# First MLP in one raw tile of 1 chunk, a tile of 2 and seven of 3, with two chunks' attention inside the first tile

## The chip, the cores and the metric
The kernel runs on 1 core of one Trainium2 chip. The metric is device time in microseconds (us) of the whole kernel, the median of 3 runs. A profile of one further execution stands beside it.

## What is computed
A gated linear attention feeds two MLPs. Per batch (4) and head (8), with head dimension 48 and 768 positions:

```python
for t in range(S):
    cur = np.einsum('bhd,bhe->bhde', u[None] * kt, vt)
    y[:, :, t] = np.einsum('bhd,bhde->bhe', rt, state + cur)
    state = wt[:, :, :, None] * state + np.einsum('bhd,bhe->bhde', kt, vt)
```

The 3072 tokens of y, 384 wide, go through two MLPs of 384 -> 2048 -> 384. The gate of the first is `h` where h >= 1, 0 where h <= -1 and `(h + 1)**2 / 4` between; that of the second is `h * sigmoid(1.702 * h)`. All arrays are fp32.

## The kernel before
**Chunks, tiles, steps.** Attention is done in 24 chunks of 128 tokens, 6 to a batch. The MLPs are done in tiles of 1 to 3 chunks; `FIRST_SIZES` lists the tiles of the first MLP, and the second has 8 tiles of 3. A tile has 16 steps, one for each slice of 128 of the 2048 hidden features; step s of the program is step f = s mod 16 of tile s div 16. In step s TensorE does `up(s)` (hidden slice into a bank of `hid`), then whatever attention is due, then `down(s-2)` (accumulation into `acc`). In the first MLP ScalarE makes Relu and Square of the hidden slice (L619, L621), and VectorE the min and max that end the gate (L789, here called gate s).

**Raw and split tiles.** The first `RAW_TILES` tiles are raw: they multiply the fp32 weights `w_raw` and fp32 x as they are (L971, L997). All others use three products of rounded halves (L976, L1001): `w_hi` is a rounded copy of a weight slot, made by ScalarE (`split_hi`, L559), `w_lo` is the rest, made in place of `w_raw` by VectorE (L767, even slots) or GpSimd (L455, odd ones). In the profile `w_lo` is named w_raw_r. The low half of slot n has to wait until `down` of slot n in the last raw tile has read `w_raw`, and a split tile needs it at step f = n of the first such tile. The activations are halved as well: `g_hi` by ScalarE (L602), `g_lo` by VectorE (L799).

**Where the order comes from.** Each engine walks the same steps, in the same loop, and each has its own queue in program order. `FINISH[c]` is the step at which TensorE finishes chunk c; the other stages are placed by it. `between(c, share)` is a step that lies that share of the way from `FINISH[c-1]` to `FINISH[c]`. The stages that matter below are these:
- VectorE: `suffixes(c)` (a scan over the decays, L691; needs the load of chunk c) at `between(c-1, 0.56)`; `scores` and `diagonal` (a_sb L727, diag_y L719) at `between(c, 0.75)`; `queries(c)` (prod L704, r_dec L712) at `FINISH[c-1]`; `result` (L737) one step after `FINISH[c]`, `result_lo` (L743) and `next_state` (L757, L760) two steps after. They stand ahead of the step's own g_lo and gate.
- ScalarE: one step after the finish and behind that step's gate, `result_hi` (L595), `products_hi` (rk_hi, L581) and `take_range` (two squares, L571 and L575); one step after `between(c, 0.19)`, `natural_keys` (k_nat, L586).
- GpSimd: `keys` (k_dec, L464), `products` (L475, L478), `products_lo` (rk_lo, L484), the checks (L492, L502) and its half of the w_lo.
- TensorE: transposes (L906) at `between(c, 0.19)`, scores (L927) and diagonal (L913, L914) at `between(c, 0.56)`, `finish` (L942, L948, L958) at `FINISH[c]`. `up(s)` waits for gate s-2; `scores(c)` waits for k_nat and the state of chunk c-1, and the first `up` of a tile waits for the x of all its chunks.
- The load queue (SyncE) issues the 16 weight slots with the first inputs among them, then, step by step, `load_v`, `load_rkw(c)` (inputs r, k, decay of chunk c), and the small moves of x (`move_last_pair`).

When each weight slot is rounded is set by two functions: the high half of slot n at step `4 + n * 27 // 16`, the low half at step `(raws - 1) * 16 + 4 + n * 3 // 2`.

The rest of the program (a general attention and a plain second pass, run only if a range check fails) takes no part here.

Of the kernel before, what the change touches and what calls it, by code (L numbers as in the profile page):

```python
# [14 lines left out]
CPT = 3  # L15
# [6 lines left out]
FS = FF // P  # L22
# [25 lines left out]
        return self.index * FS + f  # L48


FIRST_SIZES = (1, 1, 2, 2) + (CPT,) * 6
RAW_TILES = 2


def main_tiles():
    tiles, first = [], 0
    for n in FIRST_SIZES:
        tiles.append(Tile(len(tiles), 0, first, n, len(tiles) < RAW_TILES, True))
        first += n
# [7 lines left out]

FINISH = [-1, 8, 17, 25, 33, 41] + [FS * t + f for t in range(RAW_TILES + 1, len(FIRST_SIZES) - 1) for f in (1, 6, 11)]  # L70


def between(c, share):

    return FINISH[c - 1] + round(share * (FINISH[c] - FINISH[c - 1]))


def by_step(*stages):

    due = {}  # L80
    for name, step, chunks in stages:
        for c in chunks:
            due.setdefault(step(c), []).append((name, c))
    return due
# [23 lines left out]
def build(nc, rkw_in, v_in, u_in, weights_in, out):  # L108
# [3 lines left out]
    with ExitStack() as ctx:  # L112
# [66 lines left out]
        def program(chunked):  # L179
# [19 lines left out]

            def slot_hi_at(n):  # L200

                return 4 + n * 27 // FS if chunked else n - CPT

            def slot_lo_at(n):

# [7 lines left out]
            for n in range(FS):  # L213
                hi_slots.setdefault(slot_hi_at(n), []).append(n)
                lo_slots.setdefault(slot_lo_at(n), []).append(n)
                hi_slots.setdefault(second_slot_at(n), []).append(FS + n)
                lo_slots.setdefault(second_slot_at(n), []).append(FS + n)
# [112 lines left out]
            with nc.Block() as block:  # L330
                @block.sync
                def _(sp):
# [49 lines left out]
                    def load_x(t):  # L382
# [15 lines left out]
                        for k in range(CPT):  # L398
                            sp.dma_start(x_in[:, :, k * C:(k + 1) * C], x2_dram[t.first + k]).then_inc(x_loaded, 16)

                    due = by_step(("v", lambda c: FINISH[c - 2] + 1, range(2, CHUNKS)),
                                  ("move", lambda c: FINISH[c] + 2, range(1, CHUNKS)),
                                  ("rkw", lambda c: between(c - 2, 0.56), range(3, CHUNKS)))
# [45 lines left out]
                def _(pool):  # L449
# [45 lines left out]
                    def check_result(c):  # L495

                        wait(pool, x_new_ready, c + 1)
                        if tile_of[c].raw:
# [5 lines left out]

                    due = by_step(("products", lambda c: FINISH[c - 1], range(2, CHUNKS)),
                                  ("products_lo", lambda c: FINISH[c - 1] + 1, range(1, CHUNKS)),
                                  ("check", lambda c: FINISH[c] + (5 if c < RAW_TILES else 2), range(0, CHUNKS)),
                                  ("range", lambda c: FINISH[c - 1] + 2, range(1, CHUNKS)),
# [739 lines left out]
```

## Time and profile before

| | us |
|---|---|
| median of 3 runs | 959.69 (959.15 to 959.87) |
| the profiled execution, device time | 958.98 |
| its span in the profile | 954.6 |
| TensorE matmul busy | 930.2 (97%) |
| VectorE busy | 519.3 (54%) |
| ScalarE busy | 455.6 (48%) |
| GpSimd busy | 199.5 (21%) |

The span runs from the first to the last recorded instruction; the device time of the same execution is 4.4 us more. TensorE's clock was granted in full (0.998) in this execution.

### The profile page before, as it was taken

The page shows a single profiled execution, that of the slowest core. Times are in us where ns is not written, and L with a number is a line of the kernel's source. Part 1 is how long each engine was busy: PE and PEld are TensorE (multiplying, and loading weights), DVE is VectorE, ACT ScalarE, POOL GpSimd, SP SyncE. Part 2 cuts the span into 40 slices and gives each one's busy share as a digit, 9 for nine tenths or more (in the row PEclk, how much of TensorE's full clock was granted, in tenths as well). Part 3 has the DMA queues.
Part 4 walks back from the last instruction along what each step waited for, and adds up shares of the span by engine and source line. Part 5 has one row for each costly group of instructions (what it writes and reads, how often), then busy time and mean ns, then how long its engine had stood idle before and what let it go on. Part 6 is the DMA issues. An engine that isn't in the chain of part 4 may idle for free.

```text
span 954.6 us, 17206 instructions
## 1 busy us (share of the span) xinstructions
PE 930.2 (97%) x6530; PEld 906.0 (95%) x6530; DVE 519.3 (54%) x848; ACT 455.6 (48%) x945; POOL 199.5 (21%) x173
## 2 busy tenths in 40 slices
PE   5999999999999999999999999999999999999996
PEld 4899899999999999999999999999999999999996
DVE  5577868676566665676536763434334343434332
ACT  2666565654555556555457743333343333333332
POOL 5346534333233333332201310000000000000000
PEclk9999999999999999999999999999999999999999
DMA  6722232222211322321005420101010101010000
GB/s 235 288 69 92 64 92 81 95 87 73 85 61 60 93 74 71 105 68 53 5 5 165 124 77 1 50 1 50 1 50 1 51 1 50 1 50 1 25 1 28
DMA packets 37720, 61.69 MB, mean 65 GB/s; under 512 B 3136, under 2 KB 26368, under 8 KB 37632
## 3 DMA queue, kind: packets, MB, share of 16 engines
q1 hardware_dynamic: 37568, 60.51, 19.8%
q8 instruction: 53, 0.87, 0.4%
q14 instruction: 35, 0.29, 0.1%
q10 hardware_dynamic: 64, 0.02, 0.0%
HBM read 48.82 MB, written 9.44 MB: 61 GB/s over the span
## 4 chain that ended last, share of the span: by engine, by line
PE 94%; ACT 2%; DVE 1%; issue 1%; POOL 1%; DMA 1%; SPq 0%; DVEq 0%; ACTq 0%; POOLq 0%
PE acc L1001 40%; PE hid L976 40%; PE att L948 3%; PE att L927 3%; PE att L942 2%; PE hid L971 2%; PE acc L997 2%; PE att L913 1%; PE att L958 1%; PE att L906 1%; PE att L914 1%; DMA rkw<-in_rkw 0%; DVE g_lo L799 0%; ACT act_c L619 0%; ACT w_hi L559 0%
## 5 line engine op out<-in xcount | busy, mean ns | idle before, releaser
L976 PE MATMUL hid<-x_r,w_hi 128*128 128x384 f32 (+1 forms) x1536 | 377.1, 328 | 0.2 <-DVE act_r L789 0.2
L976 PEld LDWEIGHTS hid<-x_r,w_hi 128*128 128x128 f32 x1536 | 272.5, 188 | 0.5 <-issue 0.5
L1001 PE MATMUL acc<-g_hi,w_hi 128*128 128x384 f32 (+1 forms) x768 | 255.4, 333 | 2.5 <-DVE g_lo L799 2.5
L1001 PE MATMUL acc<-g_lo,w_hi 128*128 128x384 f32 (+1 forms) x768 | 251.9, 328 | 0.0
L1001 PE MATMUL acc<-g_hi,w_raw_r 128*128 128x384 f32 (+1 forms) x768 | 251.9, 328 | 0.0
L976 PE MATMUL hid<-x_r,w_raw_r 128*128 128x384 f32 (+1 forms) x768 | 251.8, 328 | 0.0
L799 DVE TENSOR_TENSOR g_lo<-act_r,g_hi 128x384 fp32r<-128x384 f32 (+1 forms) x256 | 165.7, 647 | 90.2 <-ACT g_hi L602 89.8
L602 ACT ACTIVATE g_hi<-act_r 128x384 fp32r<-128x384 f32 (+1 forms) x256 | 130.5, 510 | 139.4 <-DVE act_r L793 73.0
L793 DVE TENSOR_TENSOR act_r<-hid,act_r 128x384 f32<-128x384 f32 x128 | 71.4, 558 | 163.7 <-ACT act_r L624 163.6
L619 ACT ACTIVATE act_c<-hid,one_half 128x384 f32<-128x384 f32 (+2 forms) x160 | 82.1, 513 | 147.3 <-PE hid L976 120.2
L1001 PEld LDWEIGHTS acc<-g_hi,w_hi 128*128 128x128 f32 x768 | 144.4, 188 | 5.8 <-DVE g_lo L799 3.3
L624 ACT ACTIVATE act_r<-hid 128x384 f32<-128x384 f32 x128 | 63.0, 492 | 179.0 <-PE hid L976 179.0
L789 DVE SCALAR_TENSOR_TENSOR act_r<-act_c,hid 128x384 f32<-128x384 f32 (+2 forms) x160 | 75.5, 472 | 133.6 <-ACT act_c L621 132.7
L1001 PEld LDWEIGHTS acc<-g_lo,w_hi 128*128 128x128 f32 x768 | 144.5, 188 | 0.8
L976 PEld LDWEIGHTS hid<-x_r,w_raw_r 128*128 128x128 f32 x768 | 144.6, 188 | 0.0
L1001 PEld LDWEIGHTS acc<-g_hi,w_raw_r 128*128 128x128 f32 x768 | 144.5, 188 | 0.0
L621 ACT ACTIVATE act_c<-act_c 128x384 f32<-128x384 f32 (+2 forms) x160 | 73.6, 460 | 5.0
L475 POOL TENSOR_TENSOR rkw<-rkw 128x512 f32<-128x512 f32 x22 | 30.9, 1405 | 143.5 <-DVE r_dec L712 143.5
L484 POOL TENSOR_TENSOR rk_lo<-rkw,rk_hi 128x512 fp32r<-128x512 f32 x22 | 29.6, 1343 | 77.8 <-ACT rk_hi L581 77.8
L464 POOL TENSOR_TENSOR k_dec<-rkw,suffix 128x512 f32<-128x512 f32 x24 | 34.5, 1437 | 52.1 <-DVE suffix L691 50.6
L455 POOL TENSOR_TENSOR w_raw_r<-w_raw,w_hi 128x768 fp32r<-128x768 f32 x16 | 30.5, 1906 | 61.3 <-ACT w_hi L559 61.3
L691 DVE TENSOR_TENSOR_SCAN suffix<-rkw,restart 128x516 f32<-128x516 f32 x24 | 30.9, 1287 | 4.3 <-DMA rkw<-in_rkw 4.2
(84 smaller groups left out, 734.7 us busy)
## 6 DMA issues: line engine op xcount, KB each, us to landing
rkw<-in_rkw SPq DMA_DIRECT2D x23, 770.5 KB, 4.4
vv<-in_v SPq DMA_DIRECT2D x24, 512.0 KB, 4.0
w_raw<-in_weights SPq DMA_DIRECT2D x32, 384.0 KB, 4.2
x_scratch<-acc_out SPq DMA_DIRECT2D x24, 192.0 KB, 2.5
rkw<-x_scratch SPq DMA_DIRECT2D x24, 192.0 KB, 3.5
out<-acc_out SPq DMA_DIRECT2D x7, 576.0 KB, 3.3
x_r<-x_r SPq DMA_DIRECT2D x44, 48.0 KB, 2.2
out<-acc_out SPq DMA_DIRECT2D x3, 192.0 KB, 2.3
```

The lines of the kernel that those rows point to most:

```text
L464: nc.gpsimd.tensor_tensor(pairs(k_dec[c % 2][:, :]), pairs(part_k(c % 2)), after[:, :, 1:CW], ALU.mult).then_inc(k_dec_done, 1)
L475: nc.gpsimd.tensor_tensor(part_rk(c), part_r(b), part_k(b), ALU.mult).then_inc(rk_done, 1)
L602: nc.scalar.activation(g_hi[:, f % WR, 0:t.width], act_r[:, f % 2, 0:t.width], ACT.Copy).then_inc(g_hi_done, 1)
L619: nc.scalar.activation(to, h, ACT.Relu, bias=one_half[:, :], scale=0.5).then_inc(half_done, 1)
L621: nc.scalar.activation(to, to, ACT.Square).then_inc(square_done, 1)
L624: nc.scalar.activation(act_r[:, f % 2, :], h, ACT.Sigmoid, scale=1.702).then_inc(sigmoid_done, 1)
L691: nc.vector.tensor_tensor_scan(suffix[:, 1:1 + SCAN][:, ::-1], rkw[c % 2][:, 2 * NT + 1:2 * NT + 1 + SCAN][:, ::-1], restart[:, :, :].rear ...
L789: nc.vector.scalar_tensor_tensor(to, act_c[:, f % 2, 0:t.width], 1.0, h, ALU.min, ALU.max).then_inc(h_free, 1)
L793: nc.vector.tensor_tensor(act_r[:, f % 2, :], h, act_r[:, f % 2, :], ALU.mult).then_inc(h_free, 1)
L799: nc.vector.tensor_tensor(g_lo[:, f % WR, 0:t.width], act_r[:, f % 2, 0:t.width], g_hi[:, f % WR, 0:t.width].bitcast(F32), ALU.subtract).t ...
L976: last = nc.tensor.matmul(h, w, x[:, kc, part, 0:t.width], start=kc == 0 and n == 0, stop=kc == KC - 1 and n == 2)
L1001: last = nc.tensor.matmul(acc, w, g[:, f % WR, 0:t.width], start=f == 0 and n == 0, stop=f == FS - 1 and n == 2)
```

## The change
Three constants and one due time. The first MLP has 9 tiles in place of 10: one raw tile of 1 chunk, one split tile of 2, seven of 3. Chunks 1 and 2 finish at steps 5 and 12 (before: 8 and 17), chunks 3 to 5 at 17, 22 and 27 (before: 25, 33 and 41), chunks 6 to 8 at 33, 38 and 43 (before: 49, 54 and 59), and so on with 16 steps less. The high half of slot n is made at step 2 + n * 5 // 4 (slot 15 at step 20, before 29); the low half, by `raws`, at step 4 + n * 3 // 2 (slot 15 at step 26, before 42).

```diff
-FIRST_SIZES = (1, 1, 2, 2) + (CPT,) * 6
-RAW_TILES = 2
+FIRST_SIZES = (1, 2) + (CPT,) * 7
+RAW_TILES = 1
...
-FINISH = [-1, 8, 17, 25, 33, 41] + [FS * t + f for t in range(RAW_TILES + 1, len(FIRST_SIZES) - 1) for f in (1, 6, 11)]
+FINISH = [-1, 5, 12] + [FS * t + f for t in range(RAW_TILES, len(FIRST_SIZES) - 1) for f in (1, 6, 11)]
...
             def slot_hi_at(n):
 
-                return 4 + n * 27 // FS if chunked else n - CPT
+                return 2 + n * 5 // 4 if chunked else n - CPT
```

How it moves instructions, at three places. First, VectorE's queue in the first steps of the raw tile. L789 is the gate of a step, L691 and L697 are `suffixes(2)`, L727 and L719 are scores and diagonal of chunk 1, L704 and L712 `queries(2)`. Before:

```order
L789 SCALAR_TENSOR_TENSOR act_r<-act_c,hid 128x128 x4
L691 SCALAR_TENSOR_TENSOR suffix<-rkw,restart 128x516
L697 RECIPROCAL seed<-suffix 128x4
L789 SCALAR_TENSOR_TENSOR act_r<-act_c,hid 128x128 x2
L727 TENSOR_TENSOR a_sb<-att,before 128x512 x2
L719 TENSOR_TENSOR diag_y<-att,vv 128x512
L789 SCALAR_TENSOR_TENSOR act_r<-act_c,hid 128x128 x2
L704 SCALAR_TENSOR_TENSOR prod<-rkw,seed 128x516
```

and with the change:

```order
L789 SCALAR_TENSOR_TENSOR act_r<-act_c,hid 128x128 x2
L691 SCALAR_TENSOR_TENSOR suffix<-rkw,restart 128x516
L697 RECIPROCAL seed<-suffix 128x4
L789 SCALAR_TENSOR_TENSOR act_r<-act_c,hid 128x128
L727 TENSOR_TENSOR a_sb<-att,before 128x512 x2
L719 TENSOR_TENSOR diag_y<-att,vv 128x512
L789 SCALAR_TENSOR_TENSOR act_r<-act_c,hid 128x128 x2
L767 TENSOR_TENSOR w_raw_r<-w_raw,w_hi 128x768
L704 SCALAR_TENSOR_TENSOR prod<-rkw,seed 128x516
```

The scan of chunk 2 now has two gates ahead of it in place of four, and only one between it and the scores of chunk 1; the first w_lo (L767) stands here too.

Second, ScalarE's queue around the finish of the chunk ahead of the first split tile: chunk 2, with x_hi (L595), rk_hi (L581), the squares (L571, L575), w_hi (L559) and k_nat (L586) of chunk 3. With the change:

```order
L619 ACTIVATE act_c<-hid,one_half 128x128
L621 ACTIVATE act_c<-act_c 128x128
L595 ACTIVATE x_r<-x_new 128x4x128
L581 ACTIVATE rk_hi<-rkw 128x512
L571 ACTIVATE squares,range_new<-suffix 128x516
L575 ACTIVATE squares,range_new<-prod 128x516
L559 ACTIVATE w_hi<-w_raw 128x768
L586 ACTIVATE k_nat<-att 128x512
L619 ACTIVATE act_c<-hid,one_half 128x128
L621 ACTIVATE act_c<-act_c 128x128
L559 ACTIVATE w_hi<-w_raw 128x768
```

These are steps 13 and 14; the split tile begins at step 16. Before, the last chunk ahead of the first split tile was chunk 3, whose L595 stood at step 26, and that tile began at step 32.

Third, TensorE's queue at the end of the raw tile, with the change: the transposes of chunk 3 (L906), its scores and diagonal (L927, L913, L914), and the first rows of the split tile (L976).

```order
L906 MATMUL att<-ident,k_dec 128x128 x4
L997 MATMUL acc<-act_r,w_raw 128x128 x3
L971 MATMUL hid<-x,w_raw 128x128 x3
L997 MATMUL acc<-act_r,w_raw 128x128 x3
L971 MATMUL hid<-x,w_raw 128x128 x3
L927 MATMUL att<-r_dec,k_dec 128x128 x8
L913 MATMUL att<-rk_hi,ones_bd 128x512
L914 MATMUL att<-rk_lo,ones_bd 128x512
L997 MATMUL acc<-act_r,w_raw 128x128 x3
L976 MATMUL hid<-x_r,w_hi 128x256 x2
L976 MATMUL hid<-x_r,w_raw_r 128x256
```

Two steps of MLP work lie between the transposes of chunk 3 and its scores; before, chunk 2 had three there.

## Rows read from the trace of the kernel before
**Rows 1.** The page, part 1: busy us, share, instructions.
```profile
PE 930.2 (97%) x6530; PEld 906.0 (95%) x6530; DVE 519.3 (54%) x848; ACT 455.6 (48%) x945; POOL 199.5 (21%) x173
```
**Rows 2.** Windows: length, then busy us (instructions) by engine, PEclk, DMA share, GB/s.
```profile
20.00:140.00 120.00, 115.36 (x1110) 109.33 (x1110) 81.36 (x142) 74.53 (x186) 56.22 (x45) 1.00 0.36 124
...
80.00:100.00 20.00, 18.44 (x184) 17.41 (x185) 18.41 (x27) 9.98 (x26) 13.19 (x9) 1.00 0.29 90
...
140.00:200.00 60.00, 60.00 (x554) 57.22 (x554) 44.56 (x76) 35.28 (x83) 24.19 (x22) 1.00 0.31 100
200.00:560.00 360.00, 360.00 (x2584) 346.77 (x2583) 229.46 (x347) 203.32 (x401) 106.82 (x86) 1.00 0.25 77
```
**Rows 3.** The chain of waits: start, us, what; one half step of each tile width.
```profile
47.67 0.67 PE hid L971 x6
...
92.22 1.08 PE hid L976 x9
...
240.79 1.56 PE hid L976 x9
```
**Rows 4.** Waits of TensorE: us in total, times, longest.
```profile
PE acc L1001 <- DVE g_lo L799: 2.5, 3, 1.4
...
PE hid L971 <- DVE act_r L789: 1.8, 4, 0.7
```
**Rows 5.** Timelines of SyncE and VectorE: start, us, engine, line, what, idle before.
```profile
20.48 0.33 SPq L339 DMA_DIRECT2D rkw<-in_rkw  x1
...
28.60 1.23 DVE L691 TENSOR_TENSOR_SCAN suffix<-rkw,restart 128x516 f32<-128x516 f32 x1 [2.10 <-DMA rkw<-in_rkw]
...
29.96 0.26 DVE L789 SCALAR_TENSOR_TENSOR act_r<-act_c,hid 128x128 f32<-128x128 f32 x1
```
**Rows 6.** Timeline of TensorE and ScalarE in the first raw tile.
```profile
25.94 0.83 PE L971 MATMUL hid<-x,w_raw 128*128 128x128 f32 x6
26.70 1.16 PE L927 MATMUL att<-r_dec,k_dec 64*128 64x128 f32 x16
...
28.37 0.83 PE L997 MATMUL acc<-act_r,w_raw 128*128 128x128 f32 x6
...
23.97 0.58 ACT L586 ACTIVATE k_nat<-att 128x512 f32<-128x512 f32 x1
```
**Rows 7.** Chain of waits behind the finish of chunk 1.
```profile
38.68 0.61 ACT rk_hi L581
39.29 0.63 ACT squares L571 x2
...
40.73 0.73 ACT w_hi L559
...
41.96 0.83 ACT w_hi L559
42.79 0.48 ACT k_nat L586
```
**Rows 8.** Groups by line: count, busy us, mean ns: rounding of weights, a_sb.
```profile
L559 ACT ACTIVATE w_hi<-w_raw 128x768 fp32r<-128x768 f32 x32 | 26.6, 832 | 0.0
...
L727 DVE TENSOR_TENSOR a_sb<-att,before 128x512 f32<-128x512 f32 x48 | 30.8, 682 | 0.0
L767 DVE TENSOR_TENSOR w_raw_r<-w_raw,w_hi 128x768 fp32r<-128x768 f32 x16 | 19.0, 1186 | 1.5 <-ACT w_hi L559 1.5
...
L455 POOL TENSOR_TENSOR w_raw_r<-w_raw,w_hi 128x768 fp32r<-128x768 f32 x16 | 30.5, 1906 | 61.3 <-ACT w_hi L559 61.3
```
**Rows 9.** Windows: the second 2-chunk tile, three finishes, no rounding.
```profile
138.00:187.00 49.00, 49.00 (x487) 46.72 (x486) 36.48 (x65) 28.74 (x69) 20.65 (x18) 1.00 0.30 95
```
**Rows 10.** Timelines of VectorE, GpSimd and TensorE in the first 2-chunk tile.
```profile
95.41 1.38 DVE L799 TENSOR_TENSOR g_lo<-act_r,g_hi 128x256 fp32r<-128x256 f32 x1
...
95.17 1.34 POOL L502 TENSOR_TENSOR x_sum<-x_sum,x_new 128x512 bf16<-128x512 bf16 x1
...
96.84 0.39 PE L1001 MATMUL acc<-g_hi,w_hi 128*128 128x256 f32 x1 [1.39 <-DVE g_lo L799]
```

## The prediction
> **What bounds the kernel now.** I read the page's busy times first, then windows, the chain of waits, and TensorE's own waits. TensorE works for 930.2 of 954.6 us; VectorE and ScalarE are busy half of the time [rows 1]. From 140 us to 560 us, thus through the whole attended part that runs in tiles of 3 and the last tile of 2, TensorE never pauses [rows 2]. So the time is the sum of TensorE's instructions plus its idle stretches, and a change helps only by taking work from TensorE or pauses. Between 20 and 140 us it is busy for 115.36 of 120 us [rows 2], so 4.64 us of pauses lie there, nearly all of it waits for VectorE: four times for a gate in the raw tiles, three times for g_lo in the first tile of 2 [rows 4]. The rest of its idle time, before 20 us and at the tail, isn't touched.
>
> **The change, part by part.**
>
> *TensorE's work.* Half a step (`up` or `down`) takes 0.67 us in a raw tile of 1 chunk, 1.08 us in a split tile of 2, 1.56 us in one of 3 [rows 3], so a step is 1.34, 2.16 or 3.12 us. The 24 chunks stood in 2 raw tiles, 2 tiles of 2 and 6 of 3; now in 1, 1 and 7. Removed: 16 x 1.34 + 16 x 2.16 = 56.0 us. Added: 16 x 3.12 = 49.9 us. **Gain 6.1 us.** Per chunk, a wide tile is the cheapest. All of TensorE's attention work is the same. One store and one read of `acc` per tile go too, on other engines, where they hid.
>
> *What has to be paid.* VectorE, ScalarE and GpSimd have all their attention and rounding work left, and less TensorE time to do it in. Chunks 1 and 2, the beginning of chunk 3 and 12 of 16 high halves now fall into one tile of 16 short steps. I laid the new queues of each engine against the durations of the trace, step by step, from 19.1 us, where the first `up` starts as before. These are the places where TensorE comes out waiting.
>
> (a) *The scan of chunk 2.* It starts at 28.60 us when its input lands, and the gate behind it is made from 29.96 us to 30.2 us. The load was issued at 20.48 us, behind nine weight slots [rows 5], and the change leaves this part of the load queue alone. Before, the gate behind the scan was that of step 4, and TensorE had enough to do until then: at 26.70 us it was through `up(4)` and began the scores of chunk 1 (1.67 us with the diagonal, to 28.37) [rows 6]. Now the scan stands ahead of gate 2, so `up(4)` must wait for it, and the scores of chunk 1 come ahead of `up(4)`. TensorE is through with what it may do at 25.94 + 1.67 = 27.6 us, some 27.9 with (b); it goes on at about 30.3 us. **2.4 us.** It cannot go away unless the load comes earlier.
>
> (b) *k_nat of chunk 0.* ScalarE ends it at 24.55 us [rows 6], and the scores, now two steps earlier, are wanted at about 23.6 us (25.94 less three half steps and 0.3 us of small gaps). Moved ahead of a gate (0.6 us) it ends near 24.0 us. **0.4 us.**
>
> (c) *a_sb and diag_y of chunk 1.* Their 3 x 0.68 us (diag_y has the size of an a_sb) [rows 8] stand at step 3, ahead of gate 3 and right behind the late gate 2: 30.2 + about 1.8 (they overlap a little) + 0.25 = 32.25 us. `up(5)` could start at 31.8 us. **0.45 us.**
>
> (d) *ScalarE behind the finishes of chunks 1 and 2.* Before, rk_hi, squares, w_hi, another w_hi and k_nat, with two gates among them, filled ScalarE from 38.06 to 43.9 us [rows 7], and TensorE lost 0.95 us there and 0.4 us at each of the two next finishes, the 1.8 us of [rows 4]. Now: behind chunk 1 the gate of step 7 waits for the same chain, `up(9)` for that gate, and my count gives 0.85 us. Behind chunk 2 the distance to the next scores is 3 steps in place of 4 or 5, and these wait for k_nat, which has rk_hi, two squares and a w_hi (0.83 us, rows 8) ahead of it: TensorE through at 55.1 us, k_nat at 56.2: 1.2 us. **2.05 us**, 1.8 before. The x of chunk 2 lands about then too; the first tile of 2 wants it at 58.8 us and by my count it is there at 57.5 to 58.
>
> (e) *The first tile of 2.* Before it had two finishes with rounding around them and lost the 2.5 us at g_lo plus 0.2 [rows 4]. Now three finishes (17, 22, 27), but the high halves are done at step 20 and the low ones at 26, so two finishes have rounding beside them and the third hardly. The second tile of 2 had three finishes at just these places and no rounding: TensorE was busy for all of its 49 us with VectorE at 36.48 [rows 9]. I take 2.3 us, the old price less a little. Lower bound: 1.0 us, which the count gives when no instruction of VectorE is lengthened. Upper bound: three times the longest such wait before, 3 x 1.4 = 4.2 us [rows 4]. **2.3 us.**
>
> *What is hidden.* Loads of chunks from 3 on: each is issued 5 to 7 steps ahead of its scan; the second tile of 2 had them 5 ahead, and TensorE never waited there [rows 9]. High and low halves of the slots: slot n is needed at step 16 + n and its low half is due at step 4 + 1.5n, the last with 5 steps to spare. If this cover went, each late slot would cost about 1.2 to 1.9 us [rows 8]. From tile 2 on (step 32) everything stands as it stood from tile 4 on, and there TensorE never waited [rows 2].
>
> *The sum.* New pauses 2.4 + 0.4 + 0.45 + 2.05 + 2.3 = 7.6 us; old ones 4.64; 3.0 us more. Against the profiled execution: 958.98 - 6.1 + 3.0 = 955.9 us. That execution lay 0.7 us below the median of 959.69, so the median comes to **956.6 us**, 0.3% less.
>
> *A rule against it.* When GpSimd works on an x_sum from 95.17 to 96.51 us, VectorE's g_lo of 95.41 us takes 1.38 us in place of some 0.4, ends just behind it, and TensorE waits for 1.39 us [rows 10]. The Trainium skill (SBUF — State Buffer, section "Who interferes with whom") has it that a VectorE instruction with two SBUF inputs and a GpSimd instruction that reads SBUF want one port pair, held as an exclusive lock, so that the later one stands still until the other ends. The trace agrees in this place. By that rule the GpSimd work of the same amount in less time raises the share of such meetings; the sum above would then be nearer to its upper bound in (e), 958.5 us. It is the base of the rival "VectorE gives out" below, priced there from rows.
>
> **The rivals.**
>
> *The pauses don't grow (953.6 us).* The pauses stay at 4.6 us in all and the gain is 6.1 us. For it: two thirds of the idle time of VectorE and ScalarE. Against it: (a) is a landing time and alone brings 2.4 us; the old pauses would have to vanish at the same time. Chance 0.08.
>
> *The handover swallows the gain (959 us).* The chain from finish(2), over x_new, x_hi behind gate 13, x_lo, and a move of some 2.5 us, ends later than I count, since w_lo6 stands ahead of x_lo on VectorE, and GpSimd lengthens both. For it: only 4 steps lie between the finish and the tile, 2 of them behind the move's due time; before there were 7. Each meeting costs about 1 us [rows 10]; two of them there, and one more in each of (d) and (e), bring 2.4 us over my sum: 959.0 us. Chance 0.24.
>
> *VectorE gives out: slower (962 us).* In the first tile of 2 VectorE has the 36.48 us of [rows 9] plus four w_lo of 1.19 us, 41.2 us, in 34.6 us of MLP and some 13 us of attention on TensorE, 47.5 us. That fits. But if each of GpSimd's four w_lo (1.91 us, rows 8) stands in VectorE's way in full, it is 48.9 us, and half of the 12.5 us that VectorE was idle in [rows 9] is waiting that can't be filled, being between ScalarE's parts of one gate: 55 us, 7.6 us over TensorE's. With 5.3 us from (a) to (d): 12.9 us of pauses, 8.3 more than before, 959.7 - 6.1 + 8.3 = 961.9 us. It decides from the point where this tile costs over 8 us of pauses. For it: VectorE was busy for 18.41 of 20 us from 80 to 100 us [rows 2]. Against it: the tile before had nearly the same mix and lost 2.7 us. Chance 0.15.
>
> **The numbers.** Forecast as summed, 955 to 958: 0.53. A measurement can't tell less than about 0.2% (1.9 us) from no change. Faster by more is below 957.8: most of the forecast (0.49) and the first rival: 0.57. Within: the handover case and the rest: 0.27. Slower, over 961.6: VectorE, and one end of the handover: 0.16. The range goes from 953.9, a little over the full gain, to 961.3, the handover case with one of its kind more; what lies outside is most of the last rival and half of the first.
>
> **What would show it.** Right: TensorE idle for 7 to 8 us between 20 and about 110 us; a pause of over 2 us ended by gate 2 at 30.2 us, with the scan waiting for its load; a wait of the scores for k_nat at the raw tile's end; two or three waits for g_lo of about 1 us in the tile of 2; no pause from step 32; 1.56 us for each half step there. Wrong: TensorE waiting for a moved x at step 16 (handover); VectorE busy for over 19 of 20 us in the tile of 2 with pauses beyond 5 us (VectorE gives out); pauses in tiles of 3; or no pause at 28 us, when the load came earlier.

## The result, and the profile after

| | before | after |
|---|---|---|
| median, us | 959.56 (4 runs) | 953.25 (4 runs, 952.45 to 953.45) |
| profiled execution, device time | 958.98 | 953.11 |
| its span | 954.6 | 951.5 |
| device time less span, same execution | 4.4 | 1.6 |

The ratio is 0.9936 (95% interval 0.9924 to 0.9949): 0.6% faster, twice what was forecast, and below the range. The span came out 3.1 us shorter, and the sum (6.1 less 3.0) said 3.1 as well. What the sum had not touched, the 4.4 us around the span, shrank by 2.8 us in these two executions.

The page of the changed kernel, part 1, against [rows 1]:

```profile
PE 923.2 (97%) x6338; PEld 898.5 (94%) x6338; DVE 523.7 (55%) x832; ACT 451.1 (47%) x912; POOL 202.7 (21%) x173
```

Its windows (as [rows 2]: length, busy time of TensorE, its loads, VectorE, ScalarE, GpSimd, granted clock, DMA):

```profile
20.00:40.00 20.00, 16.15 (x158) 15.10 (x157) 9.25 (x17) 11.49 (x28) 9.78 (x10) 1.00 0.96 368
40.00:60.00 20.00, 17.05 (x179) 15.60 (x178) 17.16 (x26) 14.37 (x35) 14.84 (x12) 1.00 0.30 84
60.00:80.00 20.00, 19.10 (x186) 17.98 (x186) 19.05 (x29) 14.23 (x33) 12.11 (x10) 1.00 0.35 115
80.00:100.00 20.00, 18.49 (x195) 16.87 (x195) 19.85 (x28) 9.67 (x24) 13.55 (x9) 1.00 0.24 73
100.00:120.00 20.00, 20.00 (x179) 19.34 (x178) 13.89 (x27) 12.12 (x28) 9.10 (x8) 1.00 0.24 72
```

TensorE is idle for 9.21 us between 20 and 100 us, and not at all from there to the end of the attended part. The profile of the kernel before had 4.64 us of pauses, so they doubled. TensorE's busy time fell by 7.0 us. Its waits, against [rows 4]:

```profile
PE hid L971 <- DVE act_r L789: 4.0, 4, 2.2
PE att L927 <- ACT k_nat L586: 2.7, 2, 1.5
...
PE att L942 <- DVE diag_y L719: 1.6, 2, 1.3
...
PE att L927 <- DVE state L760: 0.5, 1, 0.5
PE acc L1001 <- DVE g_lo L799: 0.3, 1, 0.3
```

The five longest behind 20 us in TensorE's timeline (the bracket is the idle time and what ended it):

```profile
24.67 1.16 PE L927 MATMUL att<-r_dec,k_dec 64*128 64x128 f32 x16 [1.20 <-ACT k_nat L586]
...
30.73 0.91 PE L971 MATMUL hid<-x,w_raw 128*128 128x128 f32 x6 [2.23 <-DVE act_r L789]
...
42.44 0.91 PE L971 MATMUL hid<-x,w_raw 128*128 128x128 f32 x6 [0.98 <-DVE act_r L789]
...
58.71 1.16 PE L927 MATMUL att<-r_dec,k_dec 64*128 64x128 f32 x16 [1.47 <-ACT k_nat L586]
...
97.63 1.09 PE L942 MATMUL att<-r_dec,state 64*64 64x128 f32 x16 [1.26 <-DVE diag_y L719]
```

The second is gate 2 behind the scan of chunk 2, which waits for its load as in [rows 5]:

```profile
28.96 1.23 DVE L691 TENSOR_TENSOR_SCAN suffix<-rkw,restart 128x516 f32<-128x516 f32 x1 [3.52 <-DMA rkw<-in_rkw]
30.23 0.18 DVE L697 RECIPROCAL seed<-suffix 128x4 f32<-128x4 f32 x1
30.32 0.26 DVE L789 SCALAR_TENSOR_TENSOR act_r<-act_c,hid 128x128 f32<-128x128 f32 x1
```

**Where the other half came from.** Behind the last output each engine takes a conditional branch over the general attention and the plain pass. The span ends with TensorE's branch. What follows it, the code behind the jump, leaves no instruction in the profile but counts in the device time. The DMA view of the changed kernel from 944 us on shows the queues that fetch instructions (packets, MB, share):

```profile
q14 instruction: 6, 0.05, 1.0%
q8 instruction: 2, 0.03, 0.8%
```

q8 moves blocks of 16 KB (0.03 MB for 2), q14 of 8 KB. Over the whole execution q8 moved 53 blocks before and 51 now. I take it for the queue of TensorE, whose count of instructions is by far the largest and is the one that fell. The change takes out 16 steps of 6 fp32 matmuls. One fp32 matmul appears as two matmuls and two weight loads in the profile (x6 for three, [rows 3]), so 16 x 6 x 4 = 384 instructions went, and the page agrees: 192 matmuls and 192 weight loads fewer. Whether the place of the code behind the jump matters is what the first experiments ask.

The Trainium skill (Runtime: NRT & Kernel Launch, section "Instruction fetch mechanics") says that instructions come in blocks of 16 KiB, 256 instructions, prefetched in sequence, and that a taken branch out of the blocks at hand has to fetch its target first. By that, 384 instructions are one and a half blocks. The trace agrees on the block for TensorE's queue (0.87 MB in 53 packets before, two packets fewer now); a wait for the target of the branch can't be seen in it.

### The profile page after: what moved, and what is told of

Its sections match the earlier page's. It is cut to its first block, busy times and chain, and to the rows that moved or that the text cites. A ratio compares the mean times of both kernels' runs of the same rounds, so it can differ in the third digit from the quotient of the medians.

```text
span 951.5 us, 16737 instructions
## 1 busy us (share of the span) xinstructions
PE 923.2 (97%) x6338; PEld 898.5 (94%) x6338; DVE 523.7 (55%) x832; ACT 451.1 (47%) x912; POOL 202.7 (21%) x173
## 4 chain that ended last, share of the span: by engine, by line
PE 93%; DVE 2%; ACT 1%; issue 1%; DMA 1%; POOL 1%; SPq 0%; DVEq 0%; ACTq 0%; POOLq 0%
PE acc L1001 41%; PE hid L976 40%; PE att L948 3%; PE att L927 2%; PE att L942 2%; DMA rkw<-in_rkw 1%; PE att L913 1%; PE att L958 1%; DVE suffix L691 1%; PE att L906 1%; PE att L914 1%; PE hid L971 0%; PE acc L997 0%; DVE diag_y L719 0%; DVE a_sb L727 0%
## 5 line engine op out<-in xcount | busy, mean ns | idle before, releaser
L976 PE MATMUL hid<-x_r,w_hi 128*128 128x384 f32 (+1 forms) x1536 | 383.5, 331 | 0.0
L976 PEld LDWEIGHTS hid<-x_r,w_hi 128*128 128x128 f32 x1536 | 274.7, 188 | 0.0
L1001 PE MATMUL acc<-g_hi,w_hi 128*128 128x384 f32 (+1 forms) x768 | 258.1, 336 | 0.3 <-DVE g_lo L799 0.3
L1001 PE MATMUL acc<-g_lo,w_hi 128*128 128x384 f32 (+1 forms) x768 | 254.5, 331 | 0.0
L976 PE MATMUL hid<-x_r,w_raw_r 128*128 128x384 f32 (+1 forms) x768 | 254.3, 331 | 0.0
L799 DVE TENSOR_TENSOR g_lo<-act_r,g_hi 128x384 fp32r<-128x384 f32 (+1 forms) x256 | 169.5, 662 | 88.6 <-ACT g_hi L602 88.4
L619 ACT ACTIVATE act_c<-hid,one_half 128x384 f32<-128x384 f32 (+2 forms) x144 | 78.1, 543 | 149.7 <-PE hid L976 127.0
L976 PEld LDWEIGHTS hid<-x_r,w_raw_r 128*128 128x128 f32 x768 | 144.4, 188 | 0.0
L789 DVE SCALAR_TENSOR_TENSOR act_r<-act_c,hid 128x384 f32<-128x384 f32 (+2 forms) x144 | 73.0, 507 | 129.2 <-ACT act_c L621 128.7
L621 ACT ACTIVATE act_c<-act_c 128x384 f32<-128x384 f32 (+2 forms) x144 | 70.4, 489 | 4.6
L691 DVE TENSOR_TENSOR_SCAN suffix<-rkw,restart 128x516 f32<-128x516 f32 x24 | 33.9, 1413 | 5.8 <-DMA rkw<-in_rkw 5.7
```

The costliest lines, as they stand in the source:

```text
L619: nc.scalar.activation(to, h, ACT.Relu, bias=one_half[:, :], scale=0.5).then_inc(half_done, 1)
L621: nc.scalar.activation(to, to, ACT.Square).then_inc(square_done, 1)
L691: nc.vector.tensor_tensor_scan(suffix[:, 1:1 + SCAN][:, ::-1], rkw[c % 2][:, 2 * NT + 1:2 * NT + 1 + SCAN][:, ::-1], restart[:, :, :].rear ...
L789: nc.vector.scalar_tensor_tensor(to, act_c[:, f % 2, 0:t.width], 1.0, h, ALU.min, ALU.max).then_inc(h_free, 1)
L799: nc.vector.tensor_tensor(g_lo[:, f % WR, 0:t.width], act_r[:, f % 2, 0:t.width], g_hi[:, f % WR, 0:t.width].bitcast(F32), ALU.subtract).t ...
L976: last = nc.tensor.matmul(h, w, x[:, kc, part, 0:t.width], start=kc == 0 and n == 0, stop=kc == KC - 1 and n == 2)
```

## The experiments

"Outside" is the median over a kernel's runs of device time less span of the same execution. The kernel before has 4.04 us there (20 runs, beside e1 to e4), the changed one 1.70 (4 runs).

| run | median us | median span | outside |
|---|---|---|---|
| before, beside e1 to e4 | 959.42 | 955.3 | 4.04 |
| after | 953.25 | 951.35 | 1.70 |
| e1: before + 32 matmuls never run | 957.00 | 955.35 | 1.75 |
| e2: after + 32 never run | 955.33 | 952.05 | 3.46 |
| e3: before + 16 never run | 957.06 | 955.3 | 1.69 |
| e4: after, earlier load | 951.68 | 949.9 | 1.71 |
| before, beside e5 to e8 | 959.22 | 955.1 | 4.07 |
| e5: before + 64 never run | 959.21 | 955.05 | 4.00 |
| e6: after, later squares | 954.97 | 953.35 | 1.65 |
| e7: e4 and e6 together | 950.74 | 949.0 | 1.74 |
| e8: after, slower high halves | 953.44 | 951.85 | 1.59 |
| before, beside e9 to e11 | 959.22 | 955.2 | 4.12 |
| e9: before, new high halves | 960.55 | 956.45 | 4.05 |
| e10: before, early finishes | 967.08 | 962.95 | 4.27 |
| e11: before + 64 of VectorE never run | 959.13 | 955.0 | 4.15 |

### Code that never runs (e1, e2, e3, e5, e11)

The edit, with 32, 16 or 64, stands in TensorE's part of the general attention, which is jumped over:

```diff
+                                for _ in range(32 if c == 0 else 0):
+                                    nc.tensor.matmul(x_ps[0][:, :], chosen, vv[0][:, NT:2 * NT], start=True, stop=True)
                                 nc.tensor.matmul(x_ps[0][:, :], chosen, vv[0][:, NT:2 * NT], start=True, stop=True
                                                  ).then_inc(v_spread, 1)
```

e1, before with 32:

> The kernel before, with 32 more matmuls in the general attention, which is jumped over and never runs; all that runs is unchanged. Theory A (the 2.8 us that the change won outside the span hang on where the code behind the jump lies among the blocks in which instructions are fetched): the span stays at 954.6 us within 0.5, and the time outside it (4.4 us before, 1.6 with the change) moves by more than 1.5 us. Rival B (the time outside the span follows from what runs): it stays at 4.4 us within 0.6, the time at 959.6 within 0.6.

e2, after with 32:

> The changed kernel with the same 32 matmuls in the part that never runs. Theory A: span 951.5 us within 0.5, and the time outside it moves from 1.6 us, most likely up to about 4.4, the time to about 956. Rival B: time outside the span stays at 1.6 to 2.2 us, the time at 953.3.

e3, before with 16:

> As the first one, with 16 matmuls in place of 32, so that the code behind the jump stands elsewhere. Theory A: span 954.6 us, time outside it either 1.6 to 2.2 or about 4.4 us, by the place. Rival B: 4.4 us as before.

e5, before with 64:

> The kernel before with 64 more matmuls in the part that never runs, twice as many as in the first run. The page of TensorE's instructions is fetched in blocks of 16 KB; 32 such matmuls should be about half a block. Theory A with that period: the code behind the jump stands again where it stood in the kernel before, the time outside the span is back at 4.0 us (1.75 with 32 and 1.69 with 16), the time at 959.4. Rival: any added code gives 1.7 us and 957.0, and the period is another.

The executed code of e1 took the same time (span 955.35 against 955.3 us), and yet the kernel became 2.4 us faster: ratio 0.9974 (0.9964 to 0.9985). e3 did the same. e2 took from the changed kernel most of what it had won there: 1.70 us rose to 3.46. And with 64 matmuls, 256 instructions and so one whole block, e5 is back at the time of before: 0.9999 (0.9989 to 1.0009). That leaves nothing of rival B, by which the time outside follows from what runs, and it fits a period of one block. The 384 instructions of the change are one and a half blocks, and e2's half makes them two. By the period alone e2 should be back at 4.04; it has 3.46, and the 0.6 us between them stay open. So 2.3 of the 6.3 us are an accident of layout, to be had by padding too.

e11 asks whether another engine's code does it:

```diff
+                    for _ in range(64):
+                        nc.vector.memset(mix, 0.0)
                     nc.vector.memset(mix, 0.0).then_inc(mix_cleared, 1)
```

> The kernel before with 64 more instructions of VectorE in the part that never runs, about half a block of 8 KB in its queue. If it is TensorE's instructions whose place behind the jump decides: the time outside the span stays at 4.0 us and the time at 959.4. Rival: any engine's do, and it moves to 1.7 and 957.

The time stayed (1.0000, 0.9989 to 1.0011; outside 4.15 us): 64 instructions of VectorE do nothing here, where 64 of TensorE (e3) brought 2.4 us. That the place of TensorE's code decides is thus shown; why it does is not. From TensorE's branch on, every profile has two blocks of q8, those of e1 and e3 as well as those of before and e5, so no further block was seen in the slower ones.

At equal layout the change is worth 957.0 - 953.25 = 3.8 us on the good place (e1 against after) and 959.42 - 955.33 = 4.1 us on the bad one (before against e2), 0.6 of it outside the span. The forecast was 3.1.

### The scan of chunk 2 and its load (e4)

```diff
-                            if n == 8:
+                            if n == 5:
                                 load_rkw(2)
```

> The changed kernel with the load of chunk 2's inputs issued after weight slot 5 in place of slot 8 (three slots of 384 KB earlier, some 3 us at the 400 GB/s of that stretch). If the 2.2 us pause ahead of up(4) is the late scan of chunk 2: the scan starts near 25.8 us, the pause goes, the 0.4 us behind it too, and the kernel takes 950.5 to 951.5 us. Rival: the weight slots that now land later take its place (waits for w_raw), and the time stays at 953.3. Second rival: the time won is lost again at ScalarE's chain behind the finish of chunk 1, so that 952.5 remains.

951.68 us, 1.6 below after. In its profile the scan starts at 26.20 us, its wait for the load is gone, and the waits for gates fell from 4.0 to 2.0 us:

```profile
PE att L913 <- POOL rk_lo L484: 2.5, 1, 2.5
PE att L927 <- ACT k_nat L586: 2.4, 2, 1.5
PE hid L971 <- DMA x<-x: 2.2, 1, 2.2
PE hid L971 <- DVE act_r L789: 2.0, 3, 1.3
```

The pause ahead of `up(4)` is thus the load, as (a) had it. The time is 0.2 us above what I expected. Of the 2.6 us of pauses that went (2.23 and 0.41), some came back at later gates: the one behind the finish of chunk 1 waits for 1.32 us in place of 0.98, and a new one takes 0.29. The 2.5 us at rk_lo lie ahead of the first `up`, in the start-up, which is some 0.8 us later in this profile than in that of after. It is as late in the profiles of e8, e9 and e11, whose load was not moved, so this belongs to the execution and not to the edit. No wait for a weight slot came up.

### k_nat and the squares (e6, e7)

```diff
-                                  ("range", lambda c: FINISH[c - 1] + 1, range(1, CHUNKS)),
+                                  ("range", lambda c: FINISH[c - 1] + 2, range(1, CHUNKS)),
```

> The changed kernel with the two squares of the range check one step later on ScalarE, so behind k_nat in place of ahead of it. If the scores wait for k_nat because of these squares: both waits of TensorE for k_nat (1.20 us at step 2, 1.47 at step 15) fall to 0 to 0.4 us, the span to about 949.3, the time to 951.2. Rival: the squares then hold up gates or g_hi at the next step, TensorE waits for VectorE in place of ScalarE, and the time stays within 0.5 us of 953.3.

The waits for k_nat did fall, from 2.7 to 0.3 us. The kernel became slower, 954.97 us against 953.25. The rival has only half of it: all pauses together are less than before the edit (8.6 us against 9.2). TensorE's timeline and three windows of e6:

```profile
30.83 1.55 PE L971 MATMUL hid<-x,w_raw 128*128 128x128 f32 x6 [3.36 <-DVE act_r L789]
32.17 1.49 PE L997 MATMUL acc<-act_r,w_raw 128*128 128x128 f32 x6
```
```profile
20.00:24.00 4.00, 3.74 (x24) 3.47 (x24) 0.53 (x2) 2.65 (x7) 3.09 (x3) 0.58 1.02 354
27.00:31.00 4.00, 0.64 (x6) 0.48 (x5) 1.90 (x4) 1.25 (x3) 0.54 (x1) 0.99 1.01 402
31.00:35.00 4.00, 4.00 (x24) 3.88 (x26) 3.51 (x7) 1.67 (x4) 1.77 (x2) 0.59 1.05 417
```

TensorE got to the wait for gate 2 earlier, and two pauses of 1.20 and 2.23 us became 0.26 and 3.36. After the long one a half step takes 1.3 us in place of 0.67: the granted clock of these 4 us is 0.59, so most of the stretch ran at 1.2 GHz, not 2.4. TensorE's busy time rose from 923.2 to 924.7 us, which is about the 1.7 us that the kernel lost. That the joined pause made the clock fall fits the times, but is not shown by itself: in the same profile the clock is 0.58 from 20 to 24 us too, and the only long pause ahead of that is the one before the first `up`, 2.20 us.

With the load early as well, that long wait isn't there:

> Both edits together: the load of chunk 2 three slots earlier and the squares a step later. If they are separate pauses they add: 1.6 us (measured for the load alone) and what the squares bring alone, 949.5 to 950 us in all. Rival: behind the late load stands GpSimd's rk_lo (2.5 us of wait in the run with the load alone), and it bounds both: no better than 951.

950.74 us, ratio 0.9907 to before (0.9891 to 0.9924). This is the fastest version tried, 2.5 us below the changed kernel and 0.9 below e4. So the later squares, a loss of 1.7 us alone, gain 0.9 once the load is early. It missed its 949.5 to 950 by 0.7, and came out just under the 951 of its rival. Its waits:

```profile
PE hid L971 <- DVE act_r L789: 1.9, 4, 0.8
PE att L927 <- DVE state L760: 1.7, 2, 1.2
PE att L942 <- DVE diag_y L719: 1.7, 2, 1.3
```

No wait for k_nat is left; where the second stood, the scores now wait for the state of the chunk, 1.2 us in place of 1.5. Taking ScalarE's lateness away shows VectorE's, just under it.

### High halves (e8, e9) and early finishes (e10)

e8 spreads the high halves in the changed kernel:

```diff
-                return 2 + n * 5 // 4 if chunked else n - CPT
+                return 2 + n * 3 // 2 if chunked else n - CPT
```

> The changed kernel with high halves every 1.5 steps (slot n at step 2 + 1.5 n, the last at 24) in place of 1.25. If ScalarE's load in the raw tile is what makes its chains late: two w_hi fewer there, none between the squares of step 13 and k_nat of step 14, the second k_nat wait falls by 0.75 us, and so does the time, to 952.5. Rival: a w_hi moved into the tile of 2 delays a g_hi or comes just ahead of the low half that waits for it, and nothing is won or 0.5 us lost.

953.44 us: no gain. The two waits for k_nat fell from 2.7 to 0.8 us, but the wait for the state rose from 0.5 to 1.1 us, as in e7, and the wait at the gate behind the finish of chunk 1 from 0.98 to 1.73; the long pause is still 1.67 us. The rival is right about the time, not about the place.

e9 is one part of the change alone, e10 another:

```diff
-                return 4 + n * 27 // FS if chunked else n - CPT
+                return 2 + n * 5 // 4 if chunked else n - CPT
```

> The kernel before with the new times for the high halves alone (slot n at step 2 + 1.25 n, the last at 20). No instruction is added or dropped, so the time outside the span stays at 4.0 us. By my reading ScalarE has 12 of them in the first raw tile in place of 8 and the chain behind the finish of chunk 1 gets no shorter: pauses of 4.6 to 5.6 us, time 959.3 to 960.5. Rival: with the high halves gone from the first tile of 2 its waits for g_lo fall from 2.5 us to under 1, and the time to 957.8.

960.55 us, 0.12% slower (1.0012, 1.0002 to 1.0022), at the upper edge of what I expected. Its pauses come to 6.5 us, more than the 4.6 to 5.6 that I expected. Its waits for gates are 3.5 us, 1.8 before; those for g_lo are 2.5 us as before. So the earlier rounding costs 1.3 us in the raw tiles and gives nothing back in the tile of 2.

```diff
-FINISH = [-1, 8, 17, 25, 33, 41]
+FINISH = [-1, 5, 12, 25, 33, 41]
```

> The kernel before with chunks 1 and 2 finished at steps 5 and 12 (before 8 and 17), nothing else: the tiles stay, so nothing is won on TensorE. Prices the early finishes by themselves: a pause of about 2.3 us ahead of up(4) for the scan of chunk 2, 0.4 behind it, 0.9 behind the finish of chunk 1; minus what the spread of chunk 3 saves. Span 956.5 to 958, time outside it 4.0, time 961 to 962. Rival: the early scan costs nothing since later pauses shrink by as much, and the time stays at 959.4.

967.08 us, far above both. Its waits hold one that neither the kernel before nor the changed one has:

```profile
PE hid L971 <- DMA x_r<-x_r: 3.0, 1, 3.0
PE acc L1001 <- DVE g_lo L799: 2.5, 3, 1.4
PE hid L971 <- DMA x<-x: 2.2, 1, 2.2
PE hid L971 <- DVE act_r L789: 2.1, 4, 0.8
```

In the old tiles chunk 2 belongs to tile 2, whose x lies in the buffer of tile 0, so ScalarE's x_hi of chunk 2, now due at step 13, waits in the code for `up(15)`; TensorE then waits 3.0 us for a moved x. Besides, the granted clock is 0.83 from 20 to 40 us in its profile, and behind the 3.0 us the next half step takes 1.4 us at a clock of 0.57 (58 to 62 us). In the changed kernel chunk 2 is in tile 1, with a buffer of its own. The run doesn't price the early finishes alone. It shows that they need the new tiles.

## Why the prediction was wrong

It failed in a step that it made in passing. Its sum starts from the device time of the profiled execution, 958.98 us, and so carries the 4.4 us around the span over as a constant, a term put at no change without a reason. They hang on the layout of TensorE's code, and the change moved that by one and a half blocks. That is 2.3 us by the medians (e1 and e3 show it without the change) and 2.8 between the two profiled executions, and with it the forecast would have been 954. The rest of the sum, term by term, from the two profiles:

| term | forecast | measured |
|---|---|---|
| TensorE's work | -6.1 | -7.0 |
| (a) scan of chunk 2 | 2.4 | 2.23 |
| (b) k_nat of chunk 0 | 0.4 | 1.20 |
| (c) a_sb and diag_y | 0.45 | 0.41 |
| (d) behind finishes 1 and 2 | 2.05 | 0.98 + 0.41 + 1.47 = 2.86 |
| (e) tile of 2 | 2.3 | 0.36 + 0.52 + 0.25 + 1.26 = 2.39 |
| all pauses, 20 to 140 us | 7.6 | 9.2 |
| end of TensorE's last matmul | | -2.24 |
| last store and branch | 0 | -0.9 |
| span | -3.1 | -3.1 |

So the span came out right partly by luck. Work and pauses together brought 2.4 us where the sum had 3.1, and the end of the program, which the sum left at 0, made up for it. Most of that is the last store: its transfers take 1.9 us to land in all six profiles with the new tiles, 2.3 to 2.9 in all seven with the old ones. Why is open. Over all runs the median span fell by some 3.6 us (955.2 to 951.6, e2's runs included, which execute the same code).

(a) was right in place, size and cause; e4 takes it away. (b) missed the effect of `RAW_TILES`. Chunk 1 is no longer raw, so GpSimd makes its products only after r_dec; rk_hi, ahead of k_nat on ScalarE, waits for them:

```profile
21.98 0.63 ACT L581 ACTIVATE rk_hi<-rkw 128x512 fp32r<-128x512 f32 x1 [0.34 <-POOL rkw L478]
...
23.95 0.58 ACT L586 ACTIVATE k_nat<-att 128x512 f32<-128x512 f32 x1
```

k_nat ends at 24.53 us, hardly sooner than in [rows 6], though it passed a gate; and TensorE was there at 23.47. In e10, where chunk 1 is still raw, rk_hi doesn't wait and the pause is 0.50 us, near the forecast 0.4. (d) was right in mechanism, and missed one wait of 0.41 us ahead of finish(2). (e) was right in size; but 2.14 us of its waits are for diag_y and the state ahead of TensorE's attention, and only 0.25 for g_lo.

TensorE's work fell by 0.9 us more than the half steps give, but this split between work and pauses is not firm. TensorE's first twelve raw matmul records took 2.93 us in the profile before, and 1.60 in e3, which executes the same code:

```profile
19.27 1.60 PE L971 MATMUL hid<-x,w_raw 128*128 128x128 f32 x12 [2.19 <-DMA x<-x]
```

In e3 what was won there went into waits for gates: it has 928.6 us of work and 6.2 us of pauses, before 930.2 and 4.64, and their spans differ by 0.2 us. Against e3 the change takes 5.4 us of work and adds 3.0 of pauses. The sum of the two, 2.4 us, is the same either way. The profile of the changed kernel has a slow beginning too (1.65 us for its first six records, 0.94 in e6), so before's is the fairer one to set beside it. But which of the two terms the forecast had too small is open within some 1.5 us.

Of the rivals, "the pauses don't grow" gave 953.6, next to the measured time, and is wrong: they doubled, and against e3 they still grew by half. A right number from the wrong place. The handover didn't come about; TensorE never waited for the x of chunk 2. "VectorE gives out" came true in one half of its sign: in the tile of 2 VectorE is busy for 38.9 of 40 us, 60 to 100 us. The three instructions below each run beside one of GpSimd, and take 1.72, 1.95 and 1.87 us where others of their kind in this tile take 0.95, 0.41 and 1.22:

```profile
84.01 1.72 DVE L767 TENSOR_TENSOR w_raw_r<-w_raw,w_hi 128x768 fp32r<-128x768 f32 x1
...
89.29 1.95 DVE L799 TENSOR_TENSOR g_lo<-act_r,g_hi 128x256 fp32r<-128x256 f32 x1
...
91.50 1.87 DVE L691 TENSOR_TENSOR_SCAN suffix<-rkw,restart 128x516 f32<-128x516 f32 x1
```

Yet TensorE lost only 2.4 us there, not over 5. My explanation, which no run tested, is that two banks of `hid` and the two steps between `up` and `down` let VectorE be late and catch up. It was wrong that half of VectorE's idle time could not be filled: 1.1 of 40 us remained.

## What to carry to other kernels

A sum over TensorE's half steps plus a walk through the queues finds most pauses within a few tenths, but follow each constant that changes the path of a value (here: whose products wait for what), not only the table of due times. The time outside the span is no constant where a program ends with a jump over code: before crediting an edit that adds or drops many instructions with 0.2%, time it again with the skipped code padded by half a block and by a whole one. And a pause is best removed at its cause: taking away the wait ahead of one that ends at a fixed time only lengthens that one (e6), and may cost more than it brings.

## What the hardware showed that was not expected

- 64 fp32 matmuls that never run leave the time as it was, 32 or 16 take 2.4 us off it, in runs with the same span. That fits a period of one block of 16 KB of TensorE's instructions.
- A pause of 3.36 us (e6) was followed by a granted clock of 0.59 over the next 4 us, one of 3.01 us (e10) by 0.57; the pause of 2.23 us in e6's place (after) was not (1.00). But e6 also has 0.58 from 20 to 24 us, with only the 2.20 us ahead of its first `up` before it, so a pause of that length can stand ahead of a low clock too.
- The transfers of the last store landed in 1.9 us in all six profiles with the new tiles, in 2.3 to 2.9 us in all seven with the old ones.
